# Last id marks moved to GpSimd, the pass list cut in three, the turned logits in another bank, two short operations a tile taken off VectorE's routing

## What was changed

Five things are done. The last tile's marks are made by `mark_places(11)` on GpSimd, as those of the other tiles, and `mark_last` is gone. `logit_ps` lies in the bank of `lt_ps`; `gate_parts` waits for `neg_done`, and the wait for `rank_read` moves from `transpose_logits` to `ranks`. The expert's number is no longer cast to float32: `onehot` is an integer comparison with `iota_u`, and `first` is copied from `onehot`; the addition of 1e-9 goes from VectorE to ScalarE (`den`). `place_passes` is cut in three, run after steps 2, 3 and 4. TensorE's last `place_late` banks are ordered anew, and VectorE does `split_half(1, 1)` and `split_lo(2, 3)` ahead of `split_xT` and `fill_ids`.

```diff
-        logit_ps = rt_ps[:, 0:PART]
+        logit_ps = lt_ps[:, PART:2 * PART]
...
-            for t in range(LATE, TILES - 1):
+            for t in range(LATE, TILES):
                 mark_places(t)
...
                                      accum_out=exp_sum[:, t:t + 1]).then_inc(exp_done, 1)
+                act.wait_ge(exp_done, t + 1)
+                nc.scalar.activation(den[:, t:t + 1], exp_sum[:, t:t + 1], ACT.Copy, bias=1e-9).then_inc(den_done, 1)
...
                 link(nc.vector.max_index(top8i[:], top8[:], logits[:]))
-                link(nc.vector.tensor_copy(expert[:, t:t + 1], top8i[:, 0:1]))
-                nc.vector.tensor_scalar(onehot[:, t, :], ct[:, C_IOTA:C_IOTA + EXPERTS], expert[:, t:t + 1], None,
+                nc.vector.tensor_tensor(onehot[:, t, :], iota_u[:], top8i[:, 0:1].to_broadcast([PART, EXPERTS]),
                                         ALU.is_equal).then_inc(onehot_done, 1)
+                dve.wait_ge(onehot_done, t + 1)
                 if t >= LATE:
-                    nc.vector.tensor_scalar(first[:, t - LATE:t - LATE + 1], expert[:, t:t + 1], 0.0, None, ALU.is_equal)
-                dve.wait_ge(onehot_done, t + 1)
+                    nc.vector.tensor_copy(first[:, t - LATE:t - LATE + 1], onehot[:, t, 0:1])
...
-                dve.wait_ge(exp_done, t + 1)
-                link(nc.vector.tensor_scalar(den[:], exp_sum[:, t:t + 1], 1e-9, None, ALU.add))
-                nc.vector.reciprocal(inv[:], den[:])
+                dve.wait_ge(den_done, t + 1)
+                nc.vector.reciprocal(inv[:], den[:, t:t + 1])
...
-            mark_last()
...
+            split_half(1, 1)
+            split_lo(2, 3)
             split_xT(0, 0)
             split_xT(0, 1)
             fill_ids()
-            split_half(1, 1)
-            split_lo(2, 3)
...
-            expert_pass(0, (list, list, list, place_passes, list, read_numbers))
+            expert_pass(0, (list, list, count_passes, find_experts, fill_table, read_numbers))
...
+                if t >= 1:
+                    pe.wait_ge(neg_done, t)
                 pe.wait_ge(xT_done, t + 1)
...
             def transpose_logits(t):
                 pe.wait_ge(lT_done, t + 1)
-                if t >= 1:
-                    pe.wait_ge(rank_read, t)
                 nc.tensor.transpose(logit_ps, lT[:], ident).then_inc(logits_done, 1)
 
             def ranks(t):
                 pe.wait_ge(onehot_done, t + 1)
+                if t >= 1:
+                    pe.wait_ge(rank_read, t)
...
-                if t == TILES - 1:
-                    pe.wait_ge(last_marked, 2)
-                else:
-                    pe.wait_ge(marked, 2 * t + 2)
+                pe.wait_ge(marked, 2 * t + 2)
...
             transpose_x(TILES - 2)
-            place_late(LATE, (0, 1))
+            place_late(LATE, (0,))
             gate_parts(TILES - 1)
-            place_late(LATE, (2,))
+            place_late(LATE, (1,))
             ranks(TILES - 2)
-            place_late(LATE, (3,))
             transpose_logits(TILES - 1)
+            place_late(LATE, (2, 3))
             transpose_x(TILES - 1)
...
             place_late(TILES - 1, (0, 1))
+            place_late(TILES - 1, (2, 3))
             pe.wait_ge(class_done, 1)
...
-            place_late(TILES - 1, (2, 3))
             place_ids(TILES - 1)
```

More of the change, by code:

```diff
@@ L173, in build @@
         exp_sum = sb("exp_sum", [PART, TILES])
-        expert = sb("expert", [PART, TILES])
+        iota_u = sb("iota_u", [PART, EXPERTS], U32)
         onehot = sb("onehot", [PART, TILES, EXPERTS], BF16)
@@ L185, in build @@
         pos = sb("pos", [PART, TILES])
-        den = sb("den", [PART, 1])
+        den = sb("den", [PART, TILES])
         inv = sb("inv", [PART, 1])
@@ L231, in build @@
             whole = sb("whole", [PART, TILES], on=early)
[L232 to L236, removed]
             low_mark = sb("low_mark", [PART, MARKS, PART], BF16, on=early)
@@ L294, in build @@
         marked = sem("marked")
-        last_marked = sem("last_marked")
         places = sem("places")
@@ L318, in build @@
         exp_done = sem("exp_done")
+        den_done = sem("den_done")
         onehot_done = sem("onehot_done")
@@ L738, in prepare @@
                 dve.wait_ge(consts_in, 16)
+                nc.vector.tensor_copy(iota_u[:], ct[:, C_IOTA:C_IOTA + EXPERTS])
                 nc.vector.tensor_copy(before_b[:], ct[:, C_BEFORE:C_BEFORE + PART]).then_inc(setup_done, 1)
@@ L855, in split_part @@
                     last.then_inc(lo_done, 1)
[L857 to L876, removed]
             for t in range(TILES):
@@ L920, in _, with count_passes @@
             first_rows = run[:, 3, 1, ZP + EXPERTS - 1:]
-            def place_passes():
+            def count_passes():
                 link(nc.vector.tensor_scalar(stack[:, 0, :], n_e, -float(WIDE), 0.0, ALU.add, ALU.max))
@@ L931, in place_passes, with find_experts @@
                                                  run[:, i, :, ZP - step:ZP + EXPERTS - step], ALU.add))
-                pass_no = ct[:, C_PASS:C_PASS + MORE]
+            pass_no = ct[:, C_PASS:C_PASS + MORE]
+            def find_experts():
                 shape = [PART, MORE, EXPERTS]
@@ L943, in place_passes, with fill_table @@
                 link(last)
+            def fill_table():
                 nc.vector.tensor_scalar(e_row[:], pass_e[:], EXPERTS - 1.0, float(TILES), ALU.min, ALU.mult)
```

## The computation

```python
state = gamma * state + einsum('bhd,bhe->bhde', k[:, :, t], v[:, :, t])
y[:, :, t] = scale * einsum('bhd,bhde->bhe', q[:, :, t], state)

logits = x @ w_gate                       # x: 1536 x 512, w_gate: 512 x 8
expert_idx = argmax(logits, axis=1)
probs = exp(logits - logits.max(-1)); probs /= probs.sum(-1) + 1e-9
gate_w = probs[arange(N), expert_idx]
disp[e, pos] = x[i]                       # pos: rank of token i among those of its expert
h = maximum(einsum('ecd,edf->ecf', disp, w1), 0)
out[i] = gate_w[i] * einsum('ecf,efd->ecd', h, w2)[expert_idx[i], pos[i]]

h = x @ w_in;  g = h * sigmoid(h);  return g @ w_out
```

## Baseline

| | before |
|---|---|
| median of 3 runs | 519.22 us (518.62 to 519.62) |
| the profiled execution | 519.33 us, span 517.5 us |
| TensorE, VectorE, ScalarE, GpSimd busy | 96%, 65%, 52%, 22% of the span |
| granted TensorE clock, mean | 0.999 of full speed |
| chain that ended last | TensorE 88%, VectorE 7%, issue 2%, DMA 1% |
| `den` add of tile 10, VectorE (line 798) | starts at 65.71, the next operation at 65.89 |
| `place_passes`, VectorE | 85.18 to 88.47, in one piece |
| first `up` matmul of pass 0 and of pass 1 | 74.11 and 98.85; of pass 2, 119.41 |

### Profiler output for the unedited kernel

How to read it: one execution, slowest core, us unless ns; L and a number is a source line. 1 busy time by engine, 2 the same in 40 slices (tenths; PEclk the granted TensorE clock), 3 DMA queues, 4 the chain that set the end, 5 groups by cost and what they waited for, 6 DMA issues and landing times.

```text
span 517.5 us, 9089 instructions
## 1 busy us (share of the span) xinstructions
PE 499.3 (96%) x3108; PEld 430.2 (83%) x3108; DVE 334.0 (65%) x717; ACT 269.5 (52%) x563; POOL 111.5 (22%) x190
## 2 busy tenths in 40 slices
PE   5899989999999999999999999999999999999995
PEld 4788768899999999999788888888888888888884
DVE  3888879899999998999644345355345336435431
ACT  1335646888788788887543343343333334334220
POOL 2887742110201202189300000030000003000002
PEclk9999999999999999999999999999999999999999
DMA  7989547565755755755422222352222334200002
GB/s 248 371 274 377 198 160 275 193 246 200 263 184 220 264 204 195 248 179 222 138 110 81 81 82 81 114 185 109 81 82 81 99 142 167 81 0 1 0 1 81
DMA packets 15486, 81.75 MB, mean 158 GB/s; under 512 B 2933, under 2 KB 3317, under 8 KB 7008
## 3 DMA queue, kind: packets, MB, share of 16 engines
q1 hardware_dynamic: 12240, 75.02, 40.6%
q0 software_dynamic: 2400, 6.20, 3.3%
q10 hardware_dynamic: 816, 0.12, 0.2%
HBM read 76.71 MB, written 6.29 MB: 160 GB/s over the span
## 4 chain that ended last, share of the span: by engine, by line
PE 88%; DVE 7%; issue 2%; DMA 1%; ACT 0%; POOL 0%; POOLq 0%; DVEq 0%; SPq 0%; ACTq 0%
PE acc_ps L1240 9%; PE up_ps L1240 9%; PE up_ps L1233 9%; PE up_ps L1235 9%; PE up_ps L1234 9%; PE acc_ps L1233 8%; PE acc_ps L1234 8%; PE acc_ps L1235 8%; PE acc_ps L1241 4%; PE up_ps L1241 4%; PE y_ps L1075 2%; DVE w_lo L852 2%; PE y_ps L1100 1%; PE tp_ps L1225 1%; DMA tile_in<-qkv 1%
## 5 line engine op out<-in xcount | busy, mean ns | idle before, releaser
L1033 DVE TENSOR_TENSOR act_out<-up_ps,act_out 128x512 f32<-128x512 f32 x48 | 33.2, 692 | 138.9 <-ACT act_out L712 138.9
L712 ACT ACTIVATE act_out<-up_ps 128x512 f32<-128x512 f32 x48 | 28.7, 598 | 156.7 <-PE up_ps L1235 156.7
L1240 PE MATMUL up_ps<-x_two,w_hi 128*128 128x432 f32 x256 | 83.0, 374 | 1.6 <-DVE act_out L978 0.7
L1240 PE MATMUL acc_ps<-h_two,w_hi 128*128 128x432 f32 x256 | 82.5, 373 | 1.3 <-DVE h_two L983 1.3
L852 DVE TENSOR_TENSOR w_lo<-stage,w_hi 128x512 fp32r<-128x512 f32 x116 | 80.1, 691 | 0.0
L673 ACT CAST w_hi<-stage 128x512 fp32r<-128x512 f32 x128 | 77.1, 614 | 0.0
L1233 PE MATMUL up_ps<-mid_hi,w_lo 128*128 128x512 f32 x192 | 76.1, 397 | 0.4 <-DVE h_two L1038 0.4
L1235 PE MATMUL up_ps<-mid_hi,w_hi 128*128 128x512 f32 x192 | 76.3, 397 | 0.0
L1234 PE MATMUL up_ps<-mid_lo,w_hi 128*128 128x512 f32 x192 | 76.1, 396 | 0.0
L1234 PE MATMUL acc_ps<-w_lo,h_two 128*128 128x512 f32 x192 | 75.6, 394 | 0.0
L1233 PE MATMUL acc_ps<-w_hi,h_two 128*128 128x512 f32 x192 | 75.5, 393 | 0.0
(11 more groups left out here) (170 smaller groups left out, 771.1 us busy)
## 6 DMA issues: line engine op xcount, KB each, us to landing
stage<-experts SPq DMA_DIRECT2D x32, 1024.0 KB, 4.8
stage<-dense SPq DMA_DIRECT2D x24, 1024.0 KB, 4.8
tile_in<-qkv SPq DMA_DIRECT2D x7, 1024.0 KB, 8.6
stage<-qkv SPq DMA_DIRECT2D x3, 1024.0 KB, 8.7
token_rows<-x_wt SPq DMA_DIRECT2D x12, 256.0 KB, 7.2
tile_in<-qkv SPq DMA_DIRECT2D x4, 512.0 KB, 5.1
rows<-token_rows,pick POOLq DMA_INDIRECT x18, 5.1
out_sb<-decay SPq DMA_DIRECT2D x1, 256.0 KB, 4.9
```

Source lines behind the costliest of these rows:

```text
L712: nc.scalar.activation(act_out[:, g % 2, :], up_ps[:, g % 2, :], ACT.Sigmoid).then_inc(sig_done, 1)
L1033: nc.vector.tensor_tensor(act_out[:, g % 2, :], up_ps[:, g % 2, :], act_out[:, g % 2, :], ALU.mult).then_inc(silu_done, 1)
L1240: mm(halves[:, :, 0:width], hi, two[:, :, 0:width], start=first, stop=False, skip_group_check=True)
```

## Timing with the edit

New time over old: 0.9982, so close to no change.

The changed kernel takes 518.25 us (median of 10 runs, 517.59 to 519.97) against 519.21 us before (10 runs): the ratio is 0.9982 with a 95% interval of 0.9974 to 0.9989, so 0.96 us faster, with 0.6 to 1.4 us inside the interval. The forecast was 2.6 us. The profiled execution took 518.23 us, its span is 516.4 us instead of 517.5 us.

The account below looks back on a forecast made before the run. VectorE's chain was taken to bound the kernel up to about 97 us, with waits on other engines, and TensorE after; 0.8 + 1.7 + 0.1 = 2.6 us off 519.2 gave 516.6 us, range 515.3 to 518.2.

Parts of the forecast that it names:

- That TensorE sets the time from about 97 us on: Whole kernel: what shortens VectorE's path before 97 us, where TensorE takes over, should arrive at the end almost whole.
- Tiles: Routing tiles: cast and its link, about 0.19 us in some five tiles, den add in two or three; 0.8 us gained.
- Transition: Last tile to first expert pass: two weight splits fill waiting time, first sum near 76.0 instead of 77.70; 1.7 us gained.
- Pass list: First expert pass: list cut in three stalls TensorE less at step 6, VectorE's chain unchanged; 0 to 0.3 us gained.
- The strongest way to slower: GpSimd's third marks exceed 3.2 us beside busy VectorE; pass starts some 3 us later, 520.5 us; slower by over 0.2%: 0.04.

## Looking back

### Why the prediction was wrong

The direction was right, the size was not: 2.6 us forecast, 0.96 us measured, and 518.25 us lies outside the stated range, whose upper end was 518.2. The main cause: all that was gained comes from the two short operations a tile taken off VectorE (the cast of the expert's number and the addition of 1e-9), and the rest of the change, for which the greater part of the gain was forecast, gives nothing on top of that and makes the kernel slower where the two operations stay on VectorE. With the two operations alone changed the kernel took 518.41 us against 519.18 before (0.77 us faster, and 1.64 us in the trace, kept from the first expert pass to the last matmul). With everything else changed but them it took 520.27 us against 519.24 (1.03 us slower). The two numbers do not add up to the measured 0.96: they miss it by 1.2 us, with each uncertain by about half a microsecond, and by the medians the rest costs nothing once the two operations are off VectorE (518.41 us without the rest, 518.25 with it). The leads at the last matmul in the traces do add up, nearly: 1.64 - 0.42 = 1.22, against 1.10. In the traces the rest costs about half a microsecond, with the two operations or without them.

**That TensorE sets the time from about 97 us on, and VectorE through the first pass, so that a lead arrives whole:** right for the whole change. The lead was 1.10 us at the second sum of the pass, 1.11 at its last low hidden part and 1.10 at the last matmul. It isn't a law, though: with the last marks put back on VectorE the pass ended 1.96 us earlier than after the whole change, and 1.5 us of that went again in a stretch of low clock from 95.5 to 98.9 us.

**Tiles (the cast and the addition gone from VectorE), 0.8 us:** right mechanism, half the size. Cast and comparison took 0.42 us a tile, the comparison alone takes 0.17 in most tiles; with the add, 0.18 us, a tile for which VectorE is late gains about 0.4 us. The lead of `xT` grew from 0.21 us at tile 4 to 0.94 at tile 7 and 1.52 at tile 11. I had priced the cast alone at 0.19 us in five tiles, and left out that the comparison itself got shorter.

**Transition (from the last tile to the first expert pass), 1.7 us: this is the step that failed.** It said that GpSimd's marks of tile 11 would take 3.2 us, as those of tile 10 did, that the first `up` matmul would therefore start where it did, and that the first sum would move from 77.70 to 76.0, since two weight splits of VectorE no longer stood ahead of it. The first sum did start at 76.17, which looks like a hit and is none: the tiles' lead of 1.5 us is in it. With the two short operations left on VectorE it stood at 77.86, no gain at all. From `weight` of tile 11 (VectorE's last routing result) to the first sum it took 8.31 us in the kernel before, 8.64 after the whole change, and 8.80 with the two operations left on VectorE: the step cost 0.3 to 0.5 us where 1.7 was to be gained. Three things took the place of the 1.7 us.

- The marks took 3.96 us (4.14 with the two operations left on VectorE), since the two splits moved ahead ran beside them: one small GpSimd operation took 1.08 instead of 0.23 us and ended with VectorE's wide split. They also began only at 69.37 us, when GpSimd had finished tile 10, though tile 11's place was ready at about 67.8. With the splits at their old place the marks took 2.80 us, the distance to the first sum was 7.69 us, and the kernel took 517.72 us, 0.53 us less than the whole change, within the spread of the two. With the splits ahead but the marks on VectorE that distance was 7.42 us. So beside marks on GpSimd the reordering, to which I gave the whole 1.7 us, was a loss of 0.95 us up to the first sum; each of the two moves without the other was a gain, set against the 8.31 us before.
- TensorE stood still for 1.61 us in front of `place_ids(11)` and for 0.39 us behind it. The first `up` starts 0.64 us after `place_ids(11)`; in the kernel before it was 0.03 us. Why TensorE needs that time for its next instruction here, no run shows.
- After this standstill TensorE's clock was 1.2 instead of 2.4 GHz from about 75 to 78.5 us. Three matmuls put into the wait kept it at 2.4 GHz and brought the end of the first pass 0.67 us nearer to the marks. The forecast looked at the wait only as a delay.

**Pass list (cut in three), 0 to 0.3 us:** about zero, read from the traces and not tested alone. From the second sum to the last low hidden part the first pass took 17.17 us before and 17.16 after: VectorE's work was only distributed anew, and VectorE was what counted.

**The strongest way to slower (GpSimd's marks take much longer beside a busy VectorE, and the pass starts 3 us later, 520.5 us):** the mechanism was the one that happened, at 0.8 us for the marks instead of 3. I gave slower a chance of 0.04 only; without the tiles' gain the kernel did come out slower, by 1.03 us.

The sum was also put together wrongly: the first `up` starts when the later of GpSimd's chain and VectorE's chain lets it. Both of the forecast's terms went through this one point, but only the second was checked against it.

The other bank for the logits and TensorE's new order of `place_late` were in no forecast and were not tested alone; their share of the loss or gain stays open.

### What to carry to other kernels

When work moves to an engine off the path, cost it with the operations that the same change puts beside it: marks of 2.8 us became 4.0 us next to two splits on VectorE. Ask too when that engine is free, as its own queue may be the new path. Where several gains meet in one wait, work out the time of that wait once, with all of them, rather than adding them up. A new idle stretch of TensorE has a second price, the clock after it, and a shortened chain can create that stretch further on (1.80 us idle, then 1.2 GHz for 3.4 us), so look at the granted clock by stretch before crediting a lead.

### What the runs showed that I had not expected

TensorE idle for 1.8 to 2.0 us was followed by 1.2 GHz, starting 0.6 to 1.4 us after the first matmul of the expert pass or of its last products, and lasting 3.4 us: at 75.1 after the change, at 76.0 with the two operations left on VectorE, at 95.5 with the marks back on VectorE. It did not follow each time: the kernel with the splits put back and the one with three matmuls in the wait both stand idle for 1.80 us at the end of their first pass, and their traces show no such stretch there.

The executions tell the same. Of the 56 of the kernel before that ran beside the experiments, none had a mean granted clock under 0.997; of the 10 after the change, nine were at 0.995 or 0.996. With the splits put back there were five of 12 at 0.995 or 0.996, with a median of 518.72 us, and seven at 0.998 or 0.999, with a median of 517.03 us. That is a comparison of executions and not an experiment, but the difference, 1.7 us, is about that of 3.4 us at half the clock.

One thing stays open. Executions of the kernel with the two operations alone all had a clock of 0.997 or more and yet lie between 517.3 and 519.68 us; no trace here shows where those 2.4 us arise, and so why its median gained 0.77 us where its profiled execution led by 1.64.
